# Token weights turned at the end of a tile, the gate in two runs, weight splits moved on GpSimd

## The edit

The list of steps: the turning of a share's weights stands at the end of its tile, after the values, and a new step "weights" stands behind it, so that the reciprocal and `weigh` of share q are made at the end of tile 4q+3 and turned at the end of tile 4q+7. ACT adds the 1e-9, DVE takes the reciprocal. The gate's 17 steps, which stood at every second place from the projections on, stand in two unbroken runs behind the first two groups of K projections. POOL takes pieces 2 and 3 of the split right behind the gate, piece 4 behind "weights" 0 and piece 5 behind "weights" 1.

In the linear attention the second scan starts from the reciprocal of the chunk's whole product and so gives `inv` directly, in place of a scan from 1 and a multiplication; ks becomes one multiplication of 128x512 in place of four of 128x128, and ACT copies p_end. The buffer `rest` is named `inv`, `p_inv` goes, the constant `tiny` and the semaphores `prod_done` and `end_kept` come.

```diff
@@ -159,8 +159,6 @@
 
         if n % 2 == 0 and n >= 4:
             MIXTURE.append(("half", n // 2 - 2))
-        if n % 4 == 3 and n >= 7:
-            MIXTURE.append(("share", n // 2 - 2))
         last = [("values", n - 2)] if n >= 2 else []
         if n >= 4 * E - 2:
             MIXTURE += last
@@ -170,11 +168,15 @@
         MIXTURE += norm[1] + last
         if n % 2 == 0 and n >= 4:
             MIXTURE.append(("join", n // 2 - 2))
-
-    at = MIXTURE.index(("project", K_FROM - 1)) + 1
-    for i in range(GATE_STEPS + 1):
-        MIXTURE.insert(at + 2 * i, ("gate", i))
-    assert ("half", 1) in MIXTURE[at + 2 * GATE_STEPS + 1:]
+        if n % 4 == 3:
+            if n >= 7:
+                MIXTURE.append(("share", n // 2 - 2))
+            MIXTURE.append(("weights", n // 4))
+
+
+    for at, run in ((K_FROM + 1, range(GATE_EXP, GATE_STEPS + 1)), (K_FROM, range(GATE_EXP))):
+        at = MIXTURE.index(("project", at)) + 1
+        MIXTURE[at:at] = [("gate", i) for i in run]
 
...
@@ -261,7 +263,7 @@
         with nc.sbuf_tensor("fs", [P, 7 * 512], fp32) as fs:
             pass
         prod = fs[:, 0:512].rearrange("p (n t) -> p n t", n=NP)
-        rest = fs[:, 512:1024].rearrange("p (n t) -> p n t", n=NP)
+        inv = fs[:, 512:1024].rearrange("p (n t) -> p n t", n=NP)
...
@@ -292,8 +294,8 @@
         causal = sb("causal", [P, P])
         misc = sb("misc", [P, 16])
         gcol, minus_half, token = misc[:, 0:KD], misc[:, 3:4], misc[:, 4:7]
-        rstd, veps, p_inv = misc[:, 7:9], misc[:, 9:11], misc[:, 11:11 + NP]
-        zero = misc[:, 15:16]
+        rstd, veps = misc[:, 7:9], misc[:, 9:11]
+        tiny, zero = misc[:, 14:15], misc[:, 15:16]
...
@@ -509,14 +512,13 @@
             split(0)
             split(1)
 
-            pool.wait_ge(s["gate_step"], GATE_STEPS)
-            for i in range(2, len(PIECES)):
-                split(i)
+
+            later = {("gate", GATE_STEPS): (2, 3), ("weights", 0): (4,), ("weights", 1): (5,)}
 
             def mixture(step, n, b):
-                if step == "half" and n % 2 == 1:
-
-                    q = n // 2
+                if step == "weights":
+
+                    q = n
                     if q == 0:
                         pool.wait_ge(s["gate_step"], (b + 1) * GATE_STEPS)
                     pool.wait_ge(s["rs_fix"], 2 * (b * PAIRS + q) + 2)
@@ -550,9 +552,14 @@
                     g.tensor_tensor(rstd[:, r:r + 1], veps[:, r:r + 1], minus_half[:, :], ALU.pow)\
                         .then_inc(s["rstd_done"], 1)
 
-            def body(b, last):
+            def body(b, last, first=False):
                 for step, n in MIXTURE:
                     mixture(step, n, b)
+                    if first and (step, n) in later:
+                        if step == "gate":
+                            pool.wait_ge(s["gate_step"], GATE_STEPS)
+                        for i in later[step, n]:
+                            split(i)
                 for step, n in woven(not last):
                     mixture(step, n, b)
                 for w in range(NC):
@@ -562,7 +569,10 @@
                 pool.wait_ge(s["out_dma"], (b + 1) * NC * 16)
                 g.tensor_tensor(token[:, 1:2], zero, zero, ALU.add).then_inc(s["x1_free"], 1)
 
-            batches(pool, body)
+            body(0, False, True)
+            with pool.Fori(1, B - 1) as b:
+                body(b, False)
+            body(B - 1, True)
 
 
         @block.scalar
@@ -573,7 +583,13 @@
                 return a.activation(out, in_, ACT.Copy)
 
             def linear(step, c, b, banks):
-                if step == "keys":
+                if step == "alpha":
+
+                    act.wait_ge(s["prod_done"], b * NC + c + 1)
+                    if c >= 3:
+                        act.wait_ge(s["state_done"], b * (UPD + 1) + c - 1)
+                    copy(p_end[:, c % 3, :], prod[:, :, P - 1]).then_inc(s["end_kept"], 1)
+                elif step == "keys":
                     act.wait_ge(s["knT_done"], b * UPD + c + 1)
                     if c > 0:
                         act.wait_ge(s["upd_done"], b * UPD + c)
...
@@ -599,6 +615,10 @@
                 elif step == "gate" and n == GATE_EXP - 1:
                     act.wait_ge(s["gate_sub"], b + 1)
                     a.activation(gexp[:, :, :], lg[:, :, :], ACT.Exp).then_inc(s["gate_exp"], 1)
+                elif step == "weights":
+                    cols = rs[:, 4 * n:4 * n + 4]
+                    act.wait_ge(s["exp_done"], b * TILES + 4 * n + 4)
+                    a.activation(cols, cols, ACT.Identity, bias=tiny, scale=1.0).then_inc(s["rs_fix"], 1)
                 elif step == "exp":
                     act.wait_ge(s["max_done"], b * TILES + n + 1)
                     if n >= 2:
@@ -688,32 +708,32 @@
 
             def scans(c, b, banks):
                 dve.wait_ge(s["aT_done"], b * NC + c + 1)
-                if c == 0:
-                    vec.memset(rest[:, :, P - 1:P], 1.0)
-                else:
+                if c > 0:
                     dve.wait_ge(s["kq_done"], b * NC + c)
+                if c > 0 or banks is WOVEN:
+                    dve.wait_ge(s["end_kept"], b * NC + c)
                 for n in range(NP):
-                    vec.tensor_tensor_scan(prod[:, n, :], quad(banks["alpha"])[:, n, :], zeros, 1.0, ALU.mult, ALU.add)
+                    ins = vec.tensor_tensor_scan(prod[:, n, :], quad(banks["alpha"])[:, n, :], zeros, 1.0,
+                                                 ALU.mult, ALU.add)
+                ins.then_inc(s["prod_done"], 1)
+
+                dve.wait_ge(s["prod_done"], b * NC + c + 1)
+                vec.reciprocal(inv[:, :, P - 1], prod[:, :, P - 1]).then_inc(s["end_done"], 1)
+                dve.wait_ge(s["end_done"], b * NC + c + 1)
                 for n in range(NP):
-                    ins = vec.tensor_tensor_scan(rest[:, n, P - 2::-1], quad(banks["alpha"])[:, n, P - 1:0:-1],
-                                                 zeros[:, 0:P - 1], 1.0, ALU.mult, ALU.add)
+                    ins = vec.tensor_tensor_scan(inv[:, n, P - 2::-1], quad(banks["alpha"])[:, n, P - 1:0:-1],
+                                                 zeros[:, 0:P - 1], inv[:, n, P - 1:P], ALU.mult, ALU.add)
                 ins.then_inc(s["scan_done"], 1)
-                dve.wait_ge(s["scan_done"], b * NC + c + 1)
-                vec.tensor_copy(p_end[:, c % 3, :], prod[:, :, P - 1])
-                vec.reciprocal(p_inv[:, :], prod[:, :, P - 1]).then_inc(s["end_done"], 1)
 
             def linear(step, c, b, banks):
                 if step == "alpha":
                     scans(c, b, banks)
                 elif step == "scale":
-                    dve.wait_ge(s["end_done"], b * NC + c + 1)
+                    dve.wait_ge(s["scan_done"], b * NC + c + 1)
                     dve.wait_ge(s["qT_done"], b * NC + c + 1)
                     vec.tensor_tensor(qs(c, banks), quad(banks["q"]), prod, ALU.mult)
                     dve.wait_ge(s["kT_done"], b * NC + c + 1)
-                    for n in range(NP):
-                        ins = vec.scalar_tensor_tensor(ks[:, n, :], rest[:, n, :], p_inv[:, n:n + 1],
-                                                       quad(banks["k"])[:, n, :], ALU.mult, ALU.mult)
-                    ins.then_inc(s["kq_done"], 1)
+                    vec.tensor_tensor(ks, quad(banks["k"]), inv, ALU.mult).then_inc(s["kq_done"], 1)
                     if c == 0:
                         vec.memset(state[:, :, :], 0.0).then_inc(s["state_done"], 1)
                 elif step == "lscores":
@@ -731,6 +751,7 @@
                     upd = psum[:, banks["update"], 0:NP * HP].rearrange("p (n e) -> p n e", n=NP)
                     vec.tensor_tensor(state[:, :, :], upd, state[:, :, :], ALU.add).then_inc(s["state_sum"], 1)
                     dve.wait_ge(s["state_sum"], b * UPD + c + 1)
+                    dve.wait_ge(s["end_kept"], b * NC + c + 1)
                     vec.tensor_tensor(state[:, :, :], state[:, :, :],
                                       p_end[:, c % 3, :].unsqueeze(2).to_broadcast([P, NP, HP]), ALU.mult)\
                         .then_inc(s["state_done"], 1)
@@ -811,13 +832,9 @@
                     at = slice((n % 2) * P, (n % 2 + 1) * P)
                     low(probs_t[:, u % 2, LO, j0:j0 + nj, at], probs_t[:, u % 2, HI, j0:j0 + nj, at],
                         quad(B_PT[x % 2])[:, 0:nj, :]).then_inc(s["pt_lo"], 1)
-                elif step == "half" and n % 2 == 1:
-
-                    q = n // 2
-                    cols = rs[:, 4 * q:4 * q + 4]
-                    dve.wait_ge(s["exp_done"], b * TILES + 4 * q + 4)
-                    vec.tensor_scalar_add(cols, cols, 1e-9).then_inc(s["rs_fix"], 1)
-                    dve.wait_ge(s["rs_fix"], 2 * (b * PAIRS + q) + 1)
+                elif step == "weights":
+                    cols = rs[:, 4 * n:4 * n + 4]
+                    dve.wait_ge(s["rs_fix"], 2 * (b * PAIRS + n) + 1)
```

(3 more changed lines are left out.)

## The computation

```python
# linear attention, per batch and head
for t in range(S):
    state = alpha[t][:, None] * state + outer(k[t], v[t])
    y[t] = q[t] @ state
# experts: top 2 of 4, gate w = exp(sel) / (sum + 1e-9)
for e in range(E):
    a = exp(causal(scale * (x @ wq[e]) @ (x @ wk[e]).T) - rowmax)
    a /= a.sum(-1, keepdims=True) + 1e-09
    ye = a @ (x @ wv[e]) @ wo[e]
    out += mask * w * ye
# MLP
out = x + relu(norm(x) * g_ln @ w_ch1) @ w_ch2
```

## Where the time went without the edit

| what | value |
|---|---|
| time, median of 3 runs (lowest to highest) | 812.99 us (812.44 to 815.89) |
| the profiled execution's own time, and its span | 813.3 us, 811.7 us |
| busy over the span: PE, DVE, ACT, POOL | 715.0, 482.6, 290.5, 171.0 us |
| stretch 100 to 120 us: PE busy, granted clock | 8.50 us, 0.74 |
| stretch 280 to 320 us (tiles of the second batch): PE, DVE, ACT busy | 34.43, 33.44, 30.22 us |
| stretch 200 to 240 us (an MLP): PE, DVE, ACT busy | 40.00, 26.19, 7.50 us |
| stretch 20 to 40 us (linear attention alone): PE, DVE busy | 14.33, 19.52 us |
| L714, DVE, ks by 128x128: count, busy, mean | 96, 26.7 us, 342 ns |
| L711, DVE, qs by 128x512: count, busy, mean | 21, 14.4 us, 686 ns |
| L702 and L703, DVE, p_end and p_inv: count, mean | 24, 203 ns; 24, 172 ns |

### One profiled run, no edit

The page is one execution under the profiler, slowest core; times in us unless marked ns, Lnnn a source line. Parts: engine busy times, 40 slices in busy tenths (PEclk is TensorE's granted clock), DMA queues, the critical chain, the costliest instruction groups (busy, mean ns, idle before and its releaser), DMA issues. The chain is left out here.

```text
span 811.7 us, 17439 instructions
## 1 busy us (share of the span) xinstructions
PE 715.0 (88%) x6320; PEld 661.9 (82%) x6320; DVE 482.6 (59%) x1305; ACT 290.5 (36%) x725; POOL 171.0 (21%) x246
## 2 busy tenths in 40 slices
PE   4779847899999988799999889799999998889994
PEld 3559747899898878699989878689999988789994
DVE  4975837446755587546666478645666568744221
ACT  0134737321111477422111358622111258732110
POOL 5965564310000004320000002321000001430000
PEclk9999979999999999999999999999999999999998
DMA  9996000005344300003353410000532030000000
GB/s 137 166 275 126 1 1 2 1 11 84 47 84 58 100 0 2 1 1 59 60 80 59 91 32 1 2 1 22 78 60 41 21 79 1 1 1 1 20 20 20
DMA packets 119677, 37.43 MB, mean 46 GB/s; under 512 B 114896, under 2 KB 114912, under 8 KB 119584
## 3 DMA queue, kind: packets, MB, share of 16 engines
q1 hardware_dynamic: 112288, 24.78, 19.9%
q0 software_dynamic: 4128, 11.03, 4.3%
q10 hardware_dynamic: 3168, 0.39, 0.5%
HBM read 25.17 MB, written 4.72 MB: 37 GB/s over the span
## 5 line engine op out<-in xcount | busy, mean ns | idle before, releaser
L1086 PE MATMUL psum<-qk,w 128*128 128x256 f32 x1296 | 184.2, 286 | 0.0
L1100 PE MATMUL psum<-w,qk 128*128 128x384 f32 x864 | 179.2, 344 | 2.9 <-ACT share L573 2.3
L1086 PEld LDWEIGHTS psum<-qk,w 128*128 128x128 f32 x1296 | 168.1, 188 | 3.0 <-issue 1.2
L1100 PEld LDWEIGHTS psum<-w,qk 128*128 128x128 f32 x864 | 145.0, 188 | 7.8 <-issue 3.3
L855 DVE SCALAR_TENSOR_TENSOR qk<-psum,qk 128x256 fp32r<-128x256 f32 x144 | 60.7, 422 | 145.1 <-ACT qk L648 142.9
L648 ACT ACTIVATE qk<-psum 128x256 fp32r<-128x256 f32 x144 | 55.3, 384 | 255.4 <-PE psum L1086 255.4
L687 DVE TENSOR_TENSOR x_all<-psum,x_all 128x512 fp32r<-128x512 f32 (+3 forms) x152 | 75.8, 512 | 34.0 <-ACT x_all L573 32.5
L573 ACT ACTIVATE x_all<-psum 128x512 fp32r<-128x512 f32 (+3 forms) x152 | 65.8, 455 | 84.3 <-PE psum L955 61.1
L561 POOL DMA_DIRECT2D out_dram<-x_wide x24 | 13.3, 556 | 315.9 <-DVE x_wide L862 314.8
L687 DVE TENSOR_TENSOR qk<-psum,qk 64x384 fp32r<-64x384 f32 (+1 forms) x88 | 48.9, 556 | 41.9 <-ACT qk L573 40.9
L805 DVE TENSOR_REDUCE nm<-psum 128x1 f32<-128x640 f32 (+2 forms) x96 | 59.5, 620 | 17.1 <-PE psum L1013 15.9
(11 more groups left out here) (123 smaller groups left out, 1005.0 us busy)
## 6 DMA issues: line engine op xcount, KB each, us to landing
q_swap<-qk SPq DMA_DIRECT2D x32, 192.0 KB, 3.6
ld<-in_alpha_dram SPq DMA_DIRECT2D x24, 192.0 KB, 3.5
ld<-in_q_dram SPq DMA_DIRECT2D x24, 192.0 KB, 4.2
ld<-in_k_dram SPq DMA_DIRECT2D x24, 192.0 KB, 4.8
w_in<-in_moe_w_ch_dram POOLq DMA_DIRECT2D x6, 768.0 KB, 10.8
out_dram<-x_wide POOLq DMA_DIRECT2D x24, 192.0 KB, 2.3
ldv<-in_v_dram SPq DMA_DIRECT2D x22, 96.0 KB, 4.2
ldv<-in_v_dram SPq DMA_DIRECT2D x22, 64.0 KB, 3.6
```

The costliest lines, as they stand in the source:

```text
L1086: ins = mm(bank(B_UP[m % 2], MT), w1[:, wa, kt, f * P:(f + 1) * P], xnt[:, xa, kt, c0:c0 + MT], start=kt == 0 and wa == xa == HI, stop=kt ...
L1100: ins = mm(bank(B_ACC[t], DM), hid(m)[:, ha, t * P:(t + 1) * P], w2[:, wa, f, :], start=f == 0 and ha == wa == HI, stop=f == FT - 1 and wa ...
```

## A guess before measuring

The prediction took PE, DVE and ACT to be all nearly full in the tile stage. It summed 12.5 (stall) + 9 (shares) + 2 (linear attention) = 23.5 us off 813, so 790 us, between 780 and 802.

## Timing with the edit

New time over old: 0.996, so close to no change.

The changed kernel took 811.55 us (median of 9 runs, 811.27 to 813.53) beside 815.04 us (9 runs, 812.44 to 818.81) of the kernel before on the same chips: ratio 0.996, 95% interval 0.9942 to 0.9979. It is faster by 0.4%, 3.5 us of the 23.5 forecast, and the time lies above the range.

A forecast was written before the change was run, and what follows sets the result against it.

The forecast's parts named there:

- the gate's two runs hold back the last projections but free the tiles: zero: Gate steps among the K projections: later projections are delayed, the tile stage is relieved, with a net effect of zero.
- The first batch's stall, 12.5 us: First batch, PE's 11.4 us wait for `weigh` behind POOL's splits goes, plus about 1 us of slow matmuls: 12.5 us.
- The shares, 9 us: Tile stage, PE's other 23 waits for `weigh` (23.3 us) vanish; 0.4 us net gained for each share, 9 us.
- The feared waits of DVE behind ACT: Tile stage: DVE stands behind ACT's exponential and addition, starting a maximum about 0.7 us later, a good part absorbed.
- The linear attention, 2 us: Linear attention alone, bound by DVE: shorter ks, no p_end, an added round trip; about 0.3 us a chunk, 2 us.
- The way to the other side, 820 us: Tile stage: DVE behind ACT costs 24 shares 1 us net each, splits give back 12.5 us; 820 us, slower, chance 0.02.

## Looking back

### Why the prediction was wrong

The changed kernel was forecast at 790 us (780 to 802) and took 811.55 us, 0.4% faster than the kernel before (ratio 0.996, 0.9942 to 0.9979).

- **The step that failed: "the gate's two runs hold back the last projections but free the tiles: zero".** This is the main cause. The gate is the string of 17 small steps that picks two experts for each token; the change put the steps, which had stood at every second place of the list, into two unbroken runs among the K projections. The part of a batch from its first projection to its first values grew by 4.2 to 5.2 us, 19.2 us over the four batches, while the shares behind it won 19.0 us. With the gate's steps alone put back at every second place, the otherwise changed kernel took 803.64 us (ratio to before 0.9878, against 0.996), and its second to fourth batches were shorter by 3.8, 5.0 and 3.9 us. The gate's runs alone, in the kernel before, made it slower, 820.45 us (ratio 1.0076). The prediction set the cost at zero and gave no row for it, only that the tiles would be freed. What counts is who waits behind the run: the first scores wait for DVE's second group of K projections, so PE sat idle 3.9 us there in each batch instead of 0.8. About half of the added 3.2 us (1.7) is the DVE run of 2.4 us. The other half (1.5) is ACT: its exponential waits for the end of that run, and the copy that DVE needs next stands behind it. With the exponential and the subtraction before it moved behind that copy, the wait was 2.5 us and the time 805.42 us.
- **The runs do not free the tiles.** DVE does have less to do from the first scores to the first values, 8.54 us in place of 9.15 in the second batch, but that part did not get shorter. It rose from 10.9 us to 11.9 in the second batch and to 12.7 and 12.8 in the third and fourth. Even at full clock it took 11.2 and 11.3 us, in two batches of the kernel with the exponential moved.
- **The clock, not reckoned with behind this wait.** The projections of the third batch had run as fast as before (PE busy 18.1 us in both kernels). After the 3.9 us of idle time the granted clock was 0.58 over the next 6.3 us (the lower level, 1.2 GHz, for most of it, and then 2.4 GHz), and the nine matmuls of the last K projection took 2.79 us where they took 1.79 before. The Trainium skill ("TensorE: Matmul & The Clock Gate", Part 1) says that "the default state is throttled, and activity releases the throttle". The trace agrees: 0.58 right behind the idle time, 1.00 in the 6 us after it. In the kernel with the exponential moved, the clock fell behind two of four waits of 2.4 to 2.5 us, and the part from first scores to first values was 0.6 us longer there (granted clock 0.86 against 1.00). From this comes an estimate of 0.6 us of clock in the changed kernel's first two batches and about 1.5 us in the other two (12.8 less 11.3), 4 us in all.
- **The first batch's stall, 12.5 us: the stall went, but its cause was not settled rightly.** The wait of 11.4 us for the weights is gone, and the part from first values to MLP fell by 12.5 us there. The batch as a whole became only 7.4 us shorter, after 4.2 us lost ahead of the tiles and 0.9 us in the MLP. The earlier gate alone does it: with only the gate's runs added to the kernel before, the same part fell by the same 12.5 us, and the longest wait for the weights was 1.7 us with the last four pieces of POOL's weight split still together. With the gate spread again, and so late, spreading those pieces is worth only 2.4 us (803.64 against 806.03 us, within the noise; 5.0 us of the first batch in the traces), since the last of them holds up POOL's products of the second share, and PE waits 4.0 us there.
- **The shares, 9 us: right, a little large.** The move of turning and weights alone gave 7.1 us (806.22 beside 813.32; ratio 0.9907, 0.9876 to 0.9938), 1.8 to 2.3 us in each later batch. The feared waits of DVE behind ACT came to 10.3 us in 20 waits in the changed kernel, the longest 0.74 us, and the shares still became shorter. In the changed kernel's first batch this gain does not show: first values to MLP took 41.6 us with and without it.
- **The linear attention, 2 us: mis-sized.** Two kernels that differ only in it took 806.03 and 806.22 us. Their intervals are 0.2% and 0.3% wide each side, so 2 us are not excluded. But one cost was left out of the sum: the second scan, now started from a value in a tile, took 461 ns in place of 396, 0.26 us a chunk against the 0.3 us forecast as the net saving. DVE's busy time ahead of the first projection fell by 0.6 us. That DVE alone bounds this stage was said too firmly, as PE also waits for the loads of k there.
- **The way to the other side, 820 us, does not follow from its own terms.** The prediction had 24 shares lose 1 us each and the stall's gain cancelled; on 813 us that makes 837 us. The shares lost nothing.

The gains are not additive either. The stall in the first batch and the gate's place are one thing: the early gate pays in the first batch and costs in all four. So 803.64 us, with the gate spread again, is still above the forecast range: it wins back the gate's cost, but in the first batch first values to MLP takes 48.3 us there against 41.6.

### What to carry to other kernels

Price a string of small dependent operations by the first wait that lies behind it on each engine, not by its busy time. Here 2.4 us of gate steps in one run delayed the next operation of two engines, where with single steps between two projections the first scores had waited at most 0.8 us. If one link of such a string runs on a second engine, that engine is blocked from its place in the list until the string gets there, so put that link behind the copy that others need. When one batch differs from the rest (here by the splits), sum it separately: this move won the first batch 7.4 us and lost 2.1 to 2.8 us in each of the others.

### What the runs showed of the hardware

DVE's small operations took 0.17 or 0.18 us whether they had 6 columns or 24, and followed each other at 0.21 us (273.20 to 275.28 us of the changed kernel: eleven starts). The Trainium skill ("VectorE: DVE Perf Modes", the section on the TRN2 errata) says that DVE operations with their source in SBUF run slower than specified by a fixed cost for each instruction, and not by a constant factor; that the time does not change from 6 to 24 columns agrees with it.

A DVE scan of 127 columns took 396 ns when it started from a constant and 461 ns when it started from a value in a tile (96 of each).

Low clock came where it had not been before. Behind the 3.9 us wait the granted clock was 0.86 from first scores to first values of the second batch and 0.58 in the 6.3 us behind the third's, where the kernel before, behind waits of at most 0.8 us, shows 1.00 in both places. Behind waits of 2.4 to 2.5 us it fell in two batches of four.
